# Two heads' score products on opposite halves of the partitions, two pairs at a time, in the lead of an attention and MLP kernel

### What does this kernel compute?

```python
# q, k, v: (2, 8, 768, 64); n_global 8, n_local 96
scores = matmul(q, k.transpose(0, 1, 3, 2)) / sqrt(64)
rel = pos[:, None] - pos[None, :]
is_global, is_local = pos[None, :] < n_global, (rel >= 0) & (rel < n_local)
scores += -slopes * where(is_global & ~is_local, n_local, abs(rel))
scores = where(is_global | is_local, scores, -1e9)
a = softmax(scores)            # denominator + 1e-9
x = matmul(a, v)               # to (1536, 512), heads side by side
x = (s * maximum(x @ w_in, 0)**2 + b) @ w_out      # 512 -> 2048 -> 512
x = maximum(x @ w2_in, 0)**2 @ w2_out              # the same sizes
```

### Which lines change?

The queries and keys of the lead come from an array of their own, lead_in: per pair 128 partitions (head 0's 64 dimensions, then head 1's) with 128 columns of queries, 128 of own keys and, for the later pairs, 128 of keys before. The zeroing of the lower partitions and its semaphores are gone. Each head's score product is issued over its own 64 rows, into a bank of its own (LED_SCORES: four banks for two pairs). TensorE's order is now by two pairs: scores of n and n + 1, turn of n - 2, weigh of n - 3, turn of n - 1, weigh of n - 2. Turned probabilities have one bank, ps_b, so a turn waits for the copy of the one before it. Elsewhere negated_scores takes a list of two heads' banks, with the same addresses as before outside the lead.

```diff
         def led_qk(n):
             c = place(n)
-            return qk_raw[:, c] if c < HP else w_raw[:, 2 * HP + c - HP, 0:QC + KCOL]
-
-        def led_columns(n):
-            return QC + KCOL if n >= SP_PAIRS else QC + WIN
+            return (qk_raw[:, c] if c < HP else w_raw[:, 2 * HP + c - HP])[:, 0:P + WIN]
+
+        def led_keys(n):
+            return WIN if n >= SP_PAIRS else P
+
+
+        LED_SCORES = ((ps_s, ps_y[:, 1]), (ps_y[:, 0], ps_h[:, 0]))
+        LED_OUT = (ps_y[:, 2], ps_y[:, 3])
 
         def led_values(n):
...
-                sp.dma_start(led_qk(n)[0:D, 0:led_columns(n)], qk_in[n, :, 0:led_columns(n)]
+                sp.dma_start(led_qk(n)[:, 0:P + led_keys(n)], lead_in[n, :, 0:P + led_keys(n)]
...
-            def led_score_products(n, bank):
-
-                if n < HP:
-                    pe.wait_ge(pad_zeroed[n // 2], n % 2 + 1)
-                elif n < SP_PAIRS:
-                    pe.wait_ge(pad_zeroed[2], n // 2 - 1)
-                else:
-                    pe.wait_ge(pad_zeroed[2], 3 if place(n) < HP else 4)
+            def led_score_products(n):
+
                 pe.wait_ge(lead_loaded[place(n)], 16 * (n // PLACES + 1))
 
                 wait(pe, scores_read, 2 * (n - 1))
-                qk = led_qk(n)
                 for h in range(2):
-                    q = qk[:, h * P:(h + 1) * P]
-                    if n < SP_PAIRS:
-                        last = nc.tensor.matmul(bank[:, h * P:(h + 1) * P], q, qk[:, QC + h * P:QC + (h + 1) * P],
-                                                start=True, stop=True)
-                    else:
-                        last = nc.tensor.matmul(blocks(bank, h), q, window(qk, h), start=True, stop=True)
+                    qk = led_qk(n)[h * D:(h + 1) * D]
+                    last = nc.tensor.matmul(LED_SCORES[n % 2][h][:, 0:led_keys(n)], qk[:, 0:P],
+                                            qk[:, P:P + led_keys(n)], start=True, stop=True)
                 last.then_inc(scores_ready, 1)
...
-            lead_banks = (ps_s, ps_y[:, 0])
             for n in range(2):
-                led_score_products(n, lead_banks[n])
+                led_score_products(n)
             keep_clock(2)
 
             def lead():
-                t_bank, v_bank = (ps_b, ps_y[:, 1]), (ps_y[:, 2], ps_y[:, 3])
-
                 def weigh(n):
 
                     wait(pe, rows_ready, n - 1)
-                    led_value_products(n, v_bank[n % 2])
+                    led_value_products(n, LED_OUT[n % 2])
 
                 def turn(n):
 
-                    wait(pe, pt_copied, n - 1)
+                    wait(pe, pt_copied, n)
                     if n == LED:
-                        transpose_scaled(n, n % HP, t_bank[n % 2])
+                        transpose_scaled(n, n % HP, ps_b)
                         return
-                    transpose_probs(n, n % HP, t_bank[n % 2], n < SP_PAIRS)
+                    transpose_probs(n, n % HP, ps_b, n < SP_PAIRS)
 
                 def close(tile):
...
-                for n in range(2, LED + 1):
-                    led_score_products(n, lead_banks[n % 2])
+
+                for n in range(2, LED, 2):
+                    led_score_products(n)
+                    led_score_products(n + 1)
                     if n % HP == 0 and n > HP:
                         close(n // HP - 2)
                     turn(n - 2)
@@ -727,6 +720,12 @@
                         weigh(n - 3)
                     else:
                         keep_clock(3)
+                    turn(n - 1)
+                    weigh(n - 2)
+                led_score_products(LED)
+                close(LEAD - 2)
+                turn(LED - 2)
+                weigh(LED - 3)
 
                 turn(LED - 1)
                 weigh(LED - 2)
...
-            for j in (2, 3):
-                nc.scalar.memzero(qk_raw[D:P, j, 0:QC + WIN]).then_inc(pad_zeroed[1], 1)
...
-                t_bank, s_bank = (ps_b, ps_y[:, 1]), (ps_s, ps_y[:, 0])
-
                 def copy_led(n):
-                    copy_pt(n, n, t_bank[n % 2], 2 * P if n < SP_PAIRS else 4 * P)
+                    copy_pt(n, n, ps_b, 2 * P if n < SP_PAIRS else 4 * P)
...
-            def negated_scores(n, j, bank, first_tile=False):
+            def negated_scores(n, j, heads, first_tile=False):
...
-                        out=scores[:, j % 2, h * WIN:h * WIN + keys], in0=bank[:, h * keys:(h + 1) * keys],
+                        out=scores[:, j % 2, h * WIN:h * WIN + keys], in0=heads[h][:, 0:keys],
...
-            for j in (0, 1):
-                nc.vector.memset(qk_raw[D:P, j, 0:QC + WIN], 0.0).then_inc(pad_zeroed[0], 1)
...
-                pool.wait_ge(pad_zeroed[2], 4)
...
-            def zero_places():
-
-                for j in (0, 2):
-                    nc.gpsimd.memset(w_raw[D:P, 2 * HP + j:2 * HP + j + 2, 0:QC + WIN], 0.0).then_inc(pad_zeroed[2], 1)
-                nc.gpsimd.memset(qk_raw[D:P, :, QC + WIN:], 0.0).then_inc(pad_zeroed[2], 1)
-                nc.gpsimd.memset(w_raw[D:P, 2 * HP:3 * HP, QC + WIN:QC + KCOL], 0.0).then_inc(pad_zeroed[2], 1)
...
+    def lead(q, k, k_before):
+        pairs = 4 * (H // 2) + 1
+        return np.concatenate([a.reshape(-1, 2, P, D)[:pairs] for a in (q, k, k_before)], axis=2).transpose(
+            0, 1, 3, 2).reshape(pairs, 2 * D, 3 * P)
```

More of the change, by code:

```diff
@@ L21, with block_mixed_stack @@
 DROPPED = -1.0e9
-def block_mixed_stack(nc, B, H, S, D, F, qk_in, v_in, w_in, sb_in, n_in, ident_in, out):
+def block_mixed_stack(nc, B, H, S, D, F, qk_in, lead_in, v_in, w_in, sb_in, n_in, ident_in, out):
     DM = H * D
@@ L181, in block_mixed_stack @@
         zeros_ready = sem("zeros_ready")
-        pad_zeroed = [sem("pad_zeroed_dve"), sem("pad_zeroed_act"), sem("pad_zeroed_pool")]
         n_ready = sem("n_ready")
@@ L976, in lead @@
                     if n == LED:
-                        exponentials_to_scale(n, n, s_bank[n % 2])
+                        exponentials_to_scale(n, n, ps_s)
                     else:
@@ L1280, in lead @@
             def lead():
-                s_bank, v_bank = (ps_s, ps_y[:, 0]), (ps_y[:, 2], ps_y[:, 3])
                 def split_xk_lo(k, bank, columns):
@@ L1288, in normalise_led @@
                 def normalise_led(n):
-                    normalise(n, n % HP, n // HP, v_bank[n % 2])
+                    normalise(n, n % HP, n // HP, LED_OUT[n % 2])
                 for n in range(LED + 1):
@@ L1294, in lead @@
                         dve.wait_ge(bias_ready, n - SP_PAIRS + 1)
-                    negated_scores(n, n % HP, s_bank[n % 2], n < SP_PAIRS)
+                    negated_scores(n, n % HP, LED_SCORES[n % 2], n < SP_PAIRS)
                     if n < HP - 1:
@@ L1308, in lead @@
                 normalise_led(LED - 3)
-                scale_probs(LED, LED, s_bank[LED % 2])
+                scale_probs(LED, LED, ps_s)
                 normalise_led(LED - 2)
@@ L1474, in step @@
                 if new:
-                    negated_scores(n, j, ps_s)
+                    negated_scores(n, j, (ps_s[:, 0:WIN], ps_s[:, WIN:]))
                 if new and u and is_first(g) and j == 1:
@@ L1671, in _ @@
                 pool.wait_ge(flag_ready, 1)
-                zero_places()
                 window_bias()
@@ L1730 @@
         "qk_in": np.ascontiguousarray(qk_in),
+        "lead_in": np.ascontiguousarray(lead(by_tile(q), by_tile(k), before(k))),
         "v_in": np.ascontiguousarray(v_in),
```

### What does the profiler show before the change?

How to read it: one execution, slowest core, us unless ns; L and a number is a source line. 1 busy time by engine, 2 the same in 40 slices (tenths; PEclk the granted TensorE clock), 3 DMA queues, 4 the chain that set the end, 5 groups by cost and what they waited for, 6 DMA issues and landing times.

```text
span 607.5 us, 11655 instructions
## 1 busy us (share of the span) xinstructions
PE 599.7 (99%) x3485; PEld 515.8 (85%) x3485; DVE 440.4 (72%) x946; ACT 381.6 (63%) x778; POOL 294.4 (48%) x227
## 2 busy tenths in 40 slices
PE   8999999999999999999999999999999999999997
PEld 6887888888888888888888899989898989989895
DVE  8768788788878887764764667667876668876664
ACT  5766666666766666654455378565776656765663
POOL 7236655556565556645654444525344342535341
PEclk9999999999999999999999999999999999999999
DMA  7956755223333221013223300000010000100001
GB/s 173 229 176 211 206 141 139 70 80 90 80 84 88 70 70 45 0 52 126 78 98 105 104 1 2 0 1 1 1 71 1 0 2 1 69 2 1 0 0 69
DMA packets 20046, 41.51 MB, mean 68 GB/s; under 512 B 3040, under 2 KB 9312, under 8 KB 20000
## 3 DMA queue, kind: packets, MB, share of 16 engines
q1 hardware_dynamic: 19424, 40.75, 23.1%
q10 hardware_dynamic: 576, 0.20, 0.2%
HBM read 37.80 MB, written 3.15 MB: 67 GB/s over the span
## 4 chain that ended last, share of the span: by engine, by line
PE 94%; DVE 3%; issue 1%; ACT 1%; DVEq 0%; ACTq 0%
PE ps_y L676 14%; PE ps_y L668 14%; PE ps_y L670 14%; PE ps_h L640 7%; PE ps_h L648 7%; PE ps_h L653 7%; PE ps_h L873 4%; PE ps_h L872 4%; PE ps_h L871 4%; PE ps_b L585 3%; PE ps_b L576 2%; PE ps_s L873 2%; PE ps_s L872 2%; PE ps_s L871 2%; PE ps_y L612 1%; PE ps_s L565 1%
## 5 line engine op out<-in xcount | busy, mean ns | idle before, releaser
L668 PE MATMUL ps_y<-g_hi,wout_hi 128*128 128x512 f32 x384 | 150.1, 391 | 0.1
L670 PE MATMUL ps_y<-g_hi,wout_lo 128*128 128x512 f32 x384 | 149.9, 390 | 0.0
L676 PE MATMUL ps_y<-g_lo,wout_hi 128*128 128x512 f32 x384 | 106.1, 397 | 0.0
L1458 DVE TENSOR_SCALAR g_hi<-square,gate 128x512 fp32r<-128x512 f32 x48 | 50.5, 1053 | 63.1 <-ACT square L1039 63.1
L1627 POOL TENSOR_TENSOR k_lo<-qk_raw,qk_hi 128x512 fp32r<-128x512 f32 x31 | 45.9, 1482 | 89.7 <-DVE qk_hi L1164 89.7
L1645 POOL TENSOR_TENSOR wout_lo<-w_raw,wout_hi 128x512 fp32r<-128x512 f32 x48 | 64.5, 1343 | 46.2 <-ACT wout_hi L1013 46.2
L668 PEld LDWEIGHTS ps_y<-g_hi,wout_hi 128*128 128x128 f32 x384 | 72.2, 188 | 15.3 <-issue 0.8
L670 PEld LDWEIGHTS ps_y<-g_hi,wout_lo 128*128 128x128 f32 x384 | 72.2, 188 | 14.2
L676 PEld LDWEIGHTS ps_y<-g_lo,wout_hi 128*128 128x128 f32 x384 | 69.9, 188 | 12.9
L1639 POOL TENSOR_TENSOR win_parts<-w_raw,win_parts 128x512 fp32r<-128x512 f32 x48 | 66.0, 1376 | 15.8 <-ACT win_parts L910 13.5
L1093 ACT ACTIVATE relu<-h_sums 128x512 f32<-128x512 f32 x48 | 30.4, 633 | 59.7 <-DVE h_sums L1523 57.5
(11 more groups left out here) (191 smaller groups left out, 1459.8 us busy)
## 6 DMA issues: line engine op xcount, KB each, us to landing
w_raw<-w_in SPq DMA_DIRECT2D x32, 512.0 KB, 3.9
qk_raw<-qk_in SPq DMA_DIRECT2D x67, 192.0 KB, 3.4
values<-v_in SPq DMA_DIRECT2D x40, 132.0 KB, 2.9
out<-staged SPq DMA_DIRECT2D x12, 256.0 KB, 2.3
w_raw<-qk_in SPq DMA_DIRECT2D x4, 192.0 KB, 5.8
qk_raw<-qk_in SPq DMA_DIRECT2D x4, 128.0 KB, 3.5
w_raw<-qk_in SPq DMA_DIRECT2D x4, 128.0 KB, 2.9
values<-v_in SPq DMA_DIRECT2D x6, 66.0 KB, 2.5
```

The source lines that it names most:

```text
L668: nc.tensor.matmul(ps_y[:, k, 0:n], wout_hi[:, j % 2, k * P:(k + 1) * P], g, start=bank_read is not None, stop=False)
L670: nc.tensor.matmul(ps_y[:, k, 0:n], wout_lo[:, j % 2, k * P:(k + 1) * P], g, start=False, stop=False)
L676: nc.tensor.matmul(ps_y[:, k, 0:n], wout_hi[:, j % 2, k * P:(k + 1) * P], g_lo[:, j % 2, 0:n], start=False, stop=stop).then_inc(down_done, 1)
L1458: nc.vector.tensor_scalar(g_hi[:, j % 2, 0:size], squares, s_gate, b_gate, ALU.mult, ALU.add).then_inc(g_hi_done, 1)
```

### How fast was the old version?

| What | Value |
|---|---|
| Median of 3 runs | 609.31 us |
| The profiled execution's own time | 609.36 us |
| Its span in the trace | 607.5 us |
| TensorE busy over the span | 599.7 us (99%) |
| VectorE, ScalarE, GpSimd busy | 440.4, 381.6, 294.4 us |
| Transposes of a pair with 256 keys in the chain (24.41 us) | 0.44 us |
| Granted clock of TensorE | 1.00, in every slice |

### Did it help?

About level: a run takes 0.27% less time than it did.

The changed kernel takes 607.80 us (median of 11 runs, 607.55 to 607.88) against 609.36 us for the kernel before (11 runs, 609.27 to 609.49): 1.56 us less, a ratio of 0.9973 with a 95% interval of 0.9965 to 0.9981. The profiled span is 605.8 instead of 607.5 us.

What follows compares the result with a forecast made beforehand. VectorE, then TensorE, was taken to pace the lead, and TensorE to bound the kernel afterwards, starting earlier by the gain: 609.3 - 1.6 (overlap) - 1.0 (zeroing) = 606.7 us. Predicted 606.8 us, range 605.2 to 608.5.

Steps and rivals of the forecast that it cites:

- The zeroing: At the start of the lead: without GpSimd's memsets, two slowed VectorE operations shorten to about 0.3 us each, saving some 1.0 us.
- the main mechanism: In the lead's score products: the two heads' 64-row products on alternating halves overlap, counted as 1.6 us in all.
- The size of the overlap: Window scores of two pairs in the lead fall from 1.84 to about 1.24 us, including about 0.22 us for changing shape.
- four couples: Pairs 8 to 15 of the lead, by twos, each gain from overlapping scores: 2.4 us before losses.
- VectorE's and ScalarE's hand-overs: In the lead, VectorE and ScalarE, busy 3.2 and 3.4 of each 5 us, take some back: 2.4 becomes 1.6 us.
- two stretched operations: VectorE's 96-column operation (1.05 us) and the copy at 7.92 us (0.95 us), both expected at about 0.3 us without memsets.
- The single bank: In the lead, its second turn waits for a copy, mostly hidden behind 0.84 us of value products.
- The other side that the prediction named: In the lead, halves don't overlap, switches cost 0.22 us, the bank stalls 0.1 us a pair: near 611 us; slower 0.07.

### Why was the prediction right, and where its sum was wrong?

The prediction was faster, 606.8 us with a range of 605.2 to 608.5 us; measured were 607.80 us (609.36 before). The direction and the main mechanism were right, and the gain was 1.56 us instead of the 2.6 us of its sum.

**The main cause.** The two heads' products, on different halves of TensorE's rows, run at the same time. The scores of two pairs of 256 keys took 1.84 us and take 1.06 us, and the stretch in which this counts became 1.25 us shorter, of 1.7 us in the whole profiled span. With both heads put on one half and all else left, they took 1.93 us, and the stretch from pair 12's scores to the lead's last transposes took 14.16 us at full clock, against 13.27 us before the change and 12.02 us with it: without the overlap this gain turns into a loss. That kernel took 612.0 to 614.9 us; its profiled run had TensorE at half speed for the first 13 us or more, so how much of the total is due to the halves isn't shown.

**The size of the overlap: right.** It was taken from a case of halves across columns in the same kernel, at 1.24 us for two pairs with the change of shape; measured are 1.06 us and 0.15 us on the next group, 1.21 us. The Trainium skill (TensorE: Matmul & The Clock Gate, Part 3: Packing small matmuls) says that matmuls on distinct row groups of the array run concurrently; the trace agrees, with the first records of both heads starting at 22.47 us. It also says (TensorEngine Tiling (Array Packing), Key Properties) that a change of tiling mode drains TensorE; in this trace the change of shape costs 0.20 us on the first product of a block (0.41 instead of 0.21) and 0.15 us on the group behind it (0.59 instead of 0.44). With the scores one pair at a time these came twice as often, two pairs took 4.12 instead of 3.83 us, and the kernel 608.52 us: this is what the work by twos brings.

**How often it counts: wrong.** The prediction had counted four couples (two pairs with their scores behind each other), pairs 8 to 15, at 0.6 us each and took a third off for VectorE's and ScalarE's hand-overs. There were no such losses: a couple went from 4.40 to 3.83 us, with VectorE busy 4.0 of 5 us. But only what comes behind pair 10's scores counted, from there to the end of the lead 15.81 before and 14.56 us after, 1.25 us instead of the 1.6 us of the sum. These 1.25 us are two couples, pairs 12 to 15 (0.66 and 0.56 us), and 0.03 us with pair 16. That 1.25 lies near 1.6 is luck in part: too many couples and too large a loss in each set each other off. Up to pair 10 GpSimd sets the pace in the end: it builds six heads' bias tables from 8.98 to 19.55 us. The read of pair 10's scores waits for the last of them by a semaphore, and VectorE's own table operation just ahead of that read, stretched from 0.41 to 0.53 us, ends 0.28 us after it. The prediction had followed only the chain of waits, which went over VectorE and TensorE there and named GpSimd nowhere. One kernel shows it best: with the old order up to pair 7, pair 8's scores started 0.3 us earlier and VectorE came to its table operation 0.30 us earlier, which then took 0.88 us; the tables ended at 19.60 us, pair 10 was read at 20.05 us (20.00 in the changed kernel), and the kernel took 607.84 us. In the changed kernel VectorE's own work would have read pair 10 only 0.12 us earlier (an estimate: 19.30 + 0.41 + 0.17 us against 20.00 us), so speeding up GpSimd's tables alone would gain little more than that.

**The zeroing: right in cause and carried, but set off.** GpSimd's memsets did stretch VectorE's operations (the copy of 128 columns from 0.23 to 0.94 us). With memsets of the same size put back, the masks were ready 0.77 us later and the kernel took 608.63 us, about 0.8 us more; the prediction had said 1.0 us, from two stretched operations. Only one of them was on the path: the copy gave back 0.71 us, while the operation on 96 columns went from 1.05 to 0.26 us and what came behind it started no earlier (3.41 us behind the start on the counts before, 3.40 us after). What the sum also lacked is that the load of the two counts landed after 2.1 instead of 1.6 us, beside lead loads of twice as many packets, and VectorE started on the counts 0.36 us later. So the masks came only 9.18 - 8.82 = 0.36 us earlier, and GpSimd's tables with them. With that load issued first, the tables ended and pair 10 was read 0.16 us earlier, and the kernel took 607.48 us. That the packets caused the later landing is likely, not shown: it stayed at 2.08 to 2.14 us in the profiles with the new loads and the counts on ScalarE's queue, but packets alone were not varied.

**The sum, as measured in the traces:** 0.38 us up to pair 10, 1.25 us from there to the end of the lead, and 0.1 us behind it, together 1.7 us of the span (607.5 to 605.8). The profiled run of the changed kernel was the shortest of its eleven, 607.55 us; the medians differ by 1.56 us. The single bank, which the prediction had called mostly hidden, showed no cost in the total time where a second bank could be given (607.83 us); the second transposes of pairs 11 and 15, which kept it, took 0.54 instead of 0.44 us, and whether the bank is the reason isn't shown. The other side that the prediction named, halves that don't overlap and a kernel near 611 us, has a sum that doesn't come out: 8 couples with 2 x 0.22 us and 17 pairs with 0.1 us are 5.2 us, which against the zeroing's 1.0 us gives about 613.5 us. As a mechanism it was well judged: the kernel without the overlap took 612.0 us at best.

### What carries over to other kernels?

Where products use half of TensorE's rows, put them on opposite halves (here each also had a PSUM bank of its own; one bank for both was not tried), and issue as many as the banks allow behind each other, since entering and leaving the half shape together cost 0.35 us each time here. Before pricing a gain in a stretch with several busy engines, look for a long unbroken series on a third one (here GpSimd, 12 operations from 9 to 19.6 us) whose end somebody needs, and look in the program for the semaphore that it raises: the chain of waits shows only the wait that ended last and can pass the series by. As long as that series ends last, only what starts it earlier, or what comes behind it, counts. A memset on GpSimd is not free for VectorE.

### What did the runs show of the hardware?

- An operation of VectorE can be held up by one of GpSimd. A copy of 128x128 took 0.23 us alone and 0.94 us during a memset of 64x1024; a table operation with two inputs in SBUF took 0.41 us alone and 0.53 to 0.88 us when it began inside one of GpSimd's, always ending 0.28 or 0.29 us behind it. It works the other way as well: where both began at 18.86 us, VectorE's took 0.41 us and GpSimd's 1.00 instead of 0.73 us. The Trainium skill (SBUF — State Buffer, SBUF: two separate sides) describes a port pair that the two lock for a whole instruction; the trace agrees.
- TensorE's clock can fall early in the lead, in some executions of a kernel and not in others. With the memsets back, the profiled run shows this (the stretch and its length in us; busy us and instructions of TensorE, its weight loads, VectorE, ScalarE and GpSimd; granted clock, DMA share, GB/s):

```profile
10.00:12.00 2.00, 1.16 (x10) 0.91 (x11) 1.76 (x15) 1.48 (x5) 1.83 (x3) 1.00 0.54 136
12.00:14.00 2.00, 1.93 (x14) 1.68 (x14) 1.31 (x8) 1.77 (x6) 1.83 (x3) 0.78 0.28 74
14.00:20.00 6.00, 6.00 (x31) 4.83 (x30) 3.09 (x20) 2.02 (x7) 5.26 (x8) 0.50 0.71 209
```

  TensorE was busy 1.16 of 2 us ahead of it, against 1.60 us in the changed kernel in the same stretch; then the clock was at 0.50, the lower of its two levels (1.2 instead of 2.4 GHz), for more than six microseconds, and the run took 610.93 us where most took 608.6 us. What brought it down isn't shown. In the profiled run with both heads on one half the scores of a couple of first-tile pairs took 9.88 - 7.88 = 2.0 us early on and 17.12 - 16.03 = 1.09 us later, and the first products of the couple between them, at 12.96 us, still took the long time (0.72 us, against 0.41 us for those at 16.03 us). So TensorE worked at half speed until between 13 and 14 us, while the profile shows a clock of 1.00 there. Mean clocks read over a whole run hide both.
